# Attention's diagonal, output and state share as 64-weight-column matmuls on two output halves, output token-wise and then transposed

**Profiler page.** How to read it: one execution, slowest core, us unless ns; L and a number is a source line. 1 busy time by engine, 2 the same in 40 slices (tenths; PEclk the granted TensorE clock), 3 DMA queues, 4 the chain that set the end, 5 groups by cost and what they waited for, 6 DMA issues and landing times.

```text
span 1875.6 us, 31256 instructions
## 1 busy us (share of the span) xinstructions
PE 1734.7 (92%) x11304; PEld 1726.0 (92%) x11304; DVE 1364.2 (73%) x2516; ACT 825.9 (44%) x1618; POOL 266.5 (14%) x287
## 2 busy tenths in 40 slices
PE   0555699999999999999999999999999999999999
PEld 0545699999999999999999999999999999999999
DVE  7888887797877777877877877877877877842221
ACT  1454455454444444454444454454444454442222
POOL 3443431330110110110110110110110110100000
PEclk9787799999999999999999999999999999999999
DMA  3676598886775675666775675676775775567866
GB/s 67 193 221 183 179 366 305 294 314 198 208 203 178 190 217 174 198 207 190 208 204 176 188 226 174 191 207 187 210 209 173 189 225 181 169 186 223 249 220 218
DMA packets 154648, 389.04 MB, mean 207 GB/s; under 512 B 17024, under 2 KB 47744, under 8 KB 152192
## 3 DMA queue, kind: packets, MB, share of 16 engines
q1 hardware_dynamic: 154496, 387.04, 67.5%
HBM read 344.51 MB, written 42.47 MB: 206 GB/s over the span
## 4 chain that ended last, share of the span: by engine, by line
PE 73%; DVE 4%; issue 1%; ACT 0%; DMA 0%; DVEq 0%; ACTq 0%
PE ops L922 27%; PE hps L908 27%; PE sc L831 11%; PE yps L870 4%; PE sc L883 1%; DVE n_mw L586 1%; PE sc L820 1%; PE sc L845 1%; DVE K L654 0%; PE ops L940 0%; DVE A L669 0%; DVE turn L589 0%; DVE turn L590 0%; DVE U L589 0%; DVE hid L799 0%
## 5 line engine op out<-in xcount | busy, mean ns | idle before, releaser
L922 PE MATMUL ops<-wb,hid 128*128 128x384 f32 x3456 | 665.8, 339 | 7.2 <-DVE acc L750 3.1
L922 PEld LDWEIGHTS ops<-wb,hid 128*128 128x128 f32 x3456 | 596.5, 188 | 8.6 <-issue 8.2
L908 PE MATMUL hps<-xt,wa 128*128 128x384 f32 x2304 | 443.2, 336 | 4.5 <-DMA wa<-split 4.1
L831 PE MATMUL sc<-qx,K 128*128 128x128 f32 x2688 | 354.3, 289 | 71.3 <-ACT qx L428 33.4
L831 PEld LDWEIGHTS sc<-qx,K 128*128 128x128 f32 x2688 | 344.9, 204 | 74.7 <-ACT qx L428 42.9
L908 PEld LDWEIGHTS hps<-xt,wa 128*128 128x128 f32 x2304 | 401.6, 188 | 5.2 <-DMA wa<-split 4.6
L799 DVE TENSOR_TENSOR hid<-act_t,hid 128x384 fp32r<-128x384 f32 x384 | 212.6, 554 | 234.4 <-ACT act_t L510 164.5
L510 ACT ACTIVATE hid<-hps 128x384 fp32r<-128x384 f32 x256 | 125.5, 490 | 438.4 <-PE hps L908 438.1
L428 ACT ACTIVATE qx<-Q 64x512 f32<-64x512 f32 x336 | 213.8, 636 | 73.0 <-DVE Q L627 66.4
L908 PE MATMUL hps<-x2t,wa 128*128 128x384 f32 x1152 | 218.1, 336 | 1.4 <-issue 1.2
L669 DVE COPY_PREDICATED A<-masks,sc 128x512 f32<-128x512 int32 x168 | 149.6, 890 | 78.5 <-PE sc L831 78.4
(11 more groups left out here) (80 smaller groups left out, 1502.5 us busy)
## 6 DMA issues: line engine op xcount, KB each, us to landing
wa<-split SPq DMA_DIRECT2D x384, 384.0 KB, 3.8
wb<-split SPq DMA_DIRECT2D x384, 384.0 KB, 3.8
split<-w_split SPq DMA_DIRECT2D x48, 768.0 KB, 6.0
ins<-heads_in SPq DMA_DIRECT2D x48, 384.0 KB, 8.0
w_raw<-w SPq DMA_DIRECT2D x64, 192.0 KB, 4.6
vd<-values SPq DMA_DIRECT2D x24, 192.0 KB, 4.4
out<-acc SPq DMA_DIRECT2D x8, 576.0 KB, 3.4
w_raw<-w_in SPq DMA_DIRECT2D x16, 192.0 KB, 5.9
```

The lines of the kernel that those rows point to most:

```text
L831: mm = pe.matmul(sc[:, s % 2, cols], K[:, s % 2, pl, cols], qx[:, s % 2, pl, a].rearrange("p h t -> p (h t)"), start=(pl == 0), stop=(pl = ...
L908: mm = pe.matmul(hps[:, j % 2, 0:TB], w[:, a, k], x[:, c, k], start=(k + a + c == 0), stop=(k == KT_ - 1 and a == 1))
L922: mm = pe.matmul(ops[:, t, 0:DM], hid[:, j % RH, a, t * C:(t + 1) * C], wb[:, j % RB, c], start=first and a + c == 0, stop=last and a == 1)
```

**Starting point.**

| | before |
|---|---|
| median of three runs | 1878.85 us |
| the profiled execution's own time | 1877.36 us |
| its span in the trace | 1875.6 us |
| PE busy | 1734.7 us (92%) |
| DVE busy | 1364.2 us (73%) |
| ACT busy | 825.9 us (44%) |
| mean granted TensorE clock | 0.974 |
| chain that ended last, PE's share | 73% |
| PE waits before the diagonal (L820) | 27.3 us, 13.1 of it on POOL's qk, 14.1 on DVE's st |
| PE waits before transposing K (L845) | 25.3 us on DVE's A |

**Computes.**

```python
for t in range(S):                      # per batch and head
    new_re = ar * S_re - ai * S_im      # decay of token t, |a| clipped to 0.999
    new_im = ar * S_im + ai * S_re
    S_re, S_im = new_re + einsum('bhd,bhe->bhde', k[t], v[t]), new_im
    y[t] = einsum('bhd,bhde->bhe', q[t], S_re)
x = y as (3072, 384)
for e in range(4):                      # w1 384x1024, w2 1024x384
    out += p[:, e:e+1] * (relu(x @ w1[e]) @ w2[e])
h = out @ w_in                          # 384x2048
result = max(0.01 * h, h) @ w_out       # 2048x384
```

**Patch.** The output is formed with tokens on partitions: A and Q become the weights, 64 columns (tokens) at a time, for output partitions 0 to 63 and 64 to 127 (`TOKENS`), and the values and the state the moving operand, 48 and 96 columns wide. ACT copies the result to `y_tok`, TensorE transposes it back into `yps` (`turn_y`), and the rest goes on as before. The padded copy of the values (`vpad`) is gone, and the state's padding is narrower. The diagonal and the state share are also split into halves of 64 weight columns. The diagonal of the next chunk, the output and the share of this one are issued together ("z", step 12); the transposition of K moves from step 12 to 11, the merge m0 from the next chunk's step 0 to step 13, the state update from step 15 to 13. At J1 the order was s0, `transpose_acc`, s1, `mlp_in`; it becomes s1, `transpose_acc`, `mlp_in`.

```diff
-PE_AT = {0: ["s0", "s1"], 3: ["s2"], ... 10: ["s7"], 12: ["t"], 13: ["y"], 14: ["u"]}
+PE_AT = {0: ["s1"], 3: ["s2"], ... 10: ["s7"], 11: ["t"], 12: ["z"], 14: ["x"]}
-ACT_AT = {... 12: ["t"], 13: ["y", "+x1"], 14: ["+v", "+k0"], 15: ["s", "+x2"]}
+ACT_AT = {... 11: ["t"], 12: ["c"], 13: ["+x1"], 14: ["y", "s", "+k0"], 15: ["+x2"]}
-DVE_AT = {0: ["q1", "m0"], ... 12: ["+w"], 13: ["y"], 14: ["+q0", "+k0"], 15: ["s"]}
+DVE_AT = {0: ["q1"], ... 12: ["+w"], 13: ["+m0", "s"], 14: ["+q0", "+k0", "y"]}
+TOKENS = (slice(0, C // 2), slice(C // 2, C))
@@ ScalarE
-                elif what == "v":          # vpad <- vd, 48 columns at a pitch of 160
...
+                elif what == "c":
+                    act.wait_ge(y_done, n + 1)
+                    act.activation(y_tok[:], yps[:, 0:DM], ACT.Copy).then_inc(y_cpd, 1)
@@ VectorE, state: two operations of 64 partitions become one of 128
-                    dve.tensor_tensor(st[r], s_old[r], share, ALU.add).then_inc(s_rdy, 1)
+                    dve.tensor_tensor(st[:], s_old[:], share, ALU.add).then_inc(s_rdy, 2)
@@ TensorE, output
+                for a in range(NP):
+                    cols = slice(a * SPITCH, (a + 1) * SPITCH)
+                    if c:
+                        for pl in range(2):
+                            for o in TOKENS:
+                                pe.matmul(yps[o, cols], Q[:, c % 2, pl, a * C + o.start:a * C + o.stop], spad[:, pl, cols],
+                                          start=(pl == 0), stop=False)
+                    for h in (2 * a, 2 * a + 1):
+                        for o in TOKENS:
+                            mm = pe.matmul(yps[o, h * D:(h + 1) * D], A[:, h, o],
+                                           vd[:, c % 2, h * D:(h + 1) * D], start=(c == 0),
+                                           stop=(c == 0 or h % 2 == 1))
@@
+            def diagonal(n):
+                pe.wait_ge(qk_prod, n + 1)
+                pe.wait_ge(y_evd, floor(n - 1))
+                for a in range(NP):
+                    for o in TOKENS:
+                        mm = pe.matmul(yps[o, DM + 2 * a:DM + 2 * a + 2], qk[:, a * C + o.start:a * C + o.stop], heads[:], start=True, stop=True)
+                mm.then_inc(sc_done, 1)
+            def turn_y(n):
+                pe.wait_ge(y_cpd, n + 1)
+                if n + 1 < B * CB:
+                    pe.wait_ge(masked, (n + 1) * 8 + 1)
                 for k in range(KT_):
...
+                    mm = pe.transpose(yps[:, k * C:(k + 1) * C], y_tok[:, k * P:(k + 1) * P], ident[:])
+                mm.then_inc(y_turned, 1)
@@ share
-                        mm = pe.matmul(sc[:, pl, a * 2 * D:(a + 1) * 2 * D], kt[:, pl, a * C:(a + 1) * C],
-                                       vd[:, c % 2, a * 2 * D:(a + 1) * 2 * D], start=True, stop=True)
+                        for hf, o in enumerate(TOKENS):
+                            h = 2 * a + hf
+                            mm = pe.matmul(sc[o, pl, a * D:(a + 1) * D], kt[:, pl, a * C + o.start:a * C + o.stop],
+                                           vd[:, c % 2, h * D:(h + 1) * D], start=True, stop=True)
@@ phase
-                    for i, what in enumerate(PE_AT.get(j % SLC, []) if att else []):
-                        if moe and j == J1 and i == 1:
-                            transpose_acc(G)
+                    for what in PE_AT.get(j % SLC, []) if att else []:
                         attend(att[0], att[1] * CT + j // SLC, what)
                     if moe and j == J1:
-                        if not att:
-                            transpose_acc(G)
+                        transpose_acc(G)
                         mlp_in(G, j, moe[1])
```

More of the change, by code:

```diff
@@ L33 @@
 SLC = SL // CT
[L34 to L39, removed]
+SPITCH = 2 * D
+PE_AT = {0: ["s1"], 3: ["s2"], 4: ["s3"], 6: ["s4"], 7: ["s5"], 9: ["s6"], 10: ["s7"],
+         11: ["t"], 12: ["z"], 14: ["x"]}
 ACT_AT = {0: ["k1"], 1: ["n1"], 2: ["x3", "n2"], 4: ["k2", "x4"], 5: ["k3", "x5", "n3"], 6: ["x6", "n4"], 7: ["k4"],
-          8: ["x7", "k5"], 10: ["k6"], 12: ["t"], 13: ["y", "+x1"], 14: ["+v", "+k0"], 15: ["s", "+x2"]}
-DVE_AT = {0: ["q1", "m0"], 1: ["k1", "m1"], 2: ["+n1"], 3: ["q2", "m2", "+n2"],
+          8: ["x7", "k5"], 10: ["k6"], 11: ["t"], 12: ["c"], 13: ["+x1"], 14: ["y", "s", "+k0"], 15: ["+x2"]}
+DVE_AT = {0: ["q1"], 1: ["k1", "m1"], 2: ["+n1"], 3: ["q2", "m2", "+n2"],
           4: ["k2", "q3", "+n3"], 5: ["m3", "k3", "q4", "+n4"], 6: ["m4", "+n5"],
@@ L88, in program @@
         vd = sb("vd", [P, 2, DM])
-        vpad = sb("vpad", [P, H * VPITCH])
+        y_tok = sb("y_tok", [P, DM])
         A = sb("A", [P, H, C])
@@ L139, in program @@
         qk_prod = sem("qk_prod")
-        v_pad = sem("v_pad")
         q_rdy = sem("q_rdy")
@@ L153, in program @@
         y_done = sem("y_done")
+        y_cpd = sem("y_cpd")
+        y_turned = sem("y_turned")
         y_hi = sem("y_hi")
@@ L455, in attend @@
                         norm(*follower(b, c), int(what[1]))
-                elif what == "v":
[L457 to L460, removed]
+                elif what == "c":
+                    act.wait_ge(y_done, n + 1)
+                    act.activation(y_tok[:], yps[:, 0:DM], ACT.Copy).then_inc(y_cpd, 1)
                 elif c == CB - 1 and what in "ts":
@@ L468, in attend @@
                 elif what == "y":
-                    act.wait_ge(y_done, n + 1)
+                    act.wait_ge(y_turned, n + 1)
                     g = b * 2 + c // CT
@@ L522, in _ @@
                 norm(0, 0, step)
-            for what in ("x1", "k0", "v", "x2"):
+            for what in ("x1", "k0", "x2"):
                 attend(0, 0, what)
@@ L532, in _ @@
                 dve.memset(ins[32:64, half_].rearrange("p a b c -> p (a b c)"), 0.0).then_inc(gaps[half_], 1)
-            dve.memset(vpad[:], 0.0).then_inc(zeroed_v, 1)
             dve.memset(spad[:], 0.0).then_inc(zeroed_v, 1)
@@ L537, in _ @@
             dve.memset(heads[:], 0.0).then_inc(zeroed_v, 1)
-            dve.wait_ge(zeroed_v, 5)
+            dve.wait_ge(zeroed_v, 4)
             for hf in range(2):
                 dve.memset(heads[64 * hf:64 * hf + 64, hf:hf + 1], 1.0).then_inc(zeroed_v, 1)
-            dve.wait_ge(zeroed_v, 7)
+            dve.wait_ge(zeroed_v, 6)
             dve.memset(tiny[:], TINY).then_inc(zeroed_v, 1)
             dve.memset(turn[0][:, :, 1 + WIDTH:2 + WIDTH], 1.0).then_inc(zeroed_v, 1)
-            dve.wait_ge(zeroed_v, 9)
+            dve.wait_ge(zeroed_v, 8)
             dve.memset(p_sum[:], 0.0).then_inc(zeroed, 1)
@@ L660, in merge @@
                     dve.wait_ge(y_done, floor(n))
+                    dve.wait_ge(y_cpd, floor(n))
                 dve.wait_ge(sc_done, n * 8 + s + 1)
@@ L665, in merge @@
                     dve.copy_predicated(A[:], ident[:].unsqueeze(1).broadcast_to([P, H, C]).bitcast(I32),
-                                        sc[:, 0, 0:H].unsqueeze(2).broadcast_to([P, H, C])).then_inc(masked, 1)
+                                        yps[:, DM:DM + H].unsqueeze(2).broadcast_to([P, H, C])).then_inc(masked, 1)
                     return
@@ L689, in state @@
                 dve.wait_ge(u_done, n + 1)
[L690 to L693, removed]
-                        dve.tensor_tensor(st[r], s_old[r], share, ALU.add).then_inc(s_rdy, 1)
-                    else:
-                        dve.tensor_copy(st[r], share).then_inc(s_rdy, 1)
+                share = sc[:, :, 0:NP * D].rearrange("p s (a w) -> p s a w", a=NP)
+                if c:
+                    dve.tensor_tensor(st[:], s_old[:], share, ALU.add).then_inc(s_rdy, 2)
+                else:
+                    dve.tensor_copy(st[:], share).then_inc(s_rdy, 2)
             def attend(b, c, what):
@@ L801, in _ @@
             for what in ("n1", "n2", "n3", "n4", "n5", "n6", "u0", "u1", "u2", "u3", "u4", "u5", "n7",
-                         "d6", "d5", "d4", "d3", "d2", "d1", "d0", "w", "k0", "q0"):
+                         "d6", "d5", "d4", "d3", "d2", "d1", "d0", "w", "m0", "k0", "q0"):
                 attend(0, 0, what)
@@ L814, in scores @@
             def scores(n, b, c, s):
-                if s == 0:
-                    pe.wait_ge(qk_prod, n + 1)
+                if s == 1:
                     pe.wait_ge(s_rdy, floor(n * 2))
[L819 to L823, removed]
                 pe.wait_ge(qx_rdy, n * 14 + 2 * s)
@@ L850, in output @@
                 pe.wait_ge(masked, n * 8 + 8)
-                pe.wait_ge(v_pad, n + 1)
+                pe.wait_ge(v_ld[c % 2], (b * (CB // 2) + c // 2 + 1) * 16)
                 pe.wait_ge(q_rdy, n * 8 + 8)
@@ L854, in output @@
                 pe.wait_ge(y_evd, floor(n))
-                for k in range(KT_):
[L856 to L871, removed]
@@ L872, in output @@
-                mm.then_inc(y_done, 1)
+                for a in range(NP):
+                    cols = slice(a * SPITCH, (a + 1) * SPITCH)
+                    if c:
+                        for pl in range(2):
```

(15 more changed lines are left out.)

**Outcome.** New time over old: 0.9849, so faster.

The changed kernel takes 1849.56 us (median of four runs, 1848.33 to 1850.26) against 1878.2 us for the kernel before (median of four): a ratio of 0.9849, 95% interval 0.9836 to 0.9862, or 28.6 us less. Its profiled execution took 1850.26 us with a span of 1848.5 us.

The account below looks back on a forecast made before the run. It took TensorE's instructions to bound 21 of 24 chunks, VectorE's chain the first three. Output burst -19, order at J1 +11, first phase -4 sum to -12 us: 1866 us, range 1828 to 1890.

Parts of the forecast that it names:

- TensorE's instructions set the time beside the MLPs: From 200 to 1800 us TensorE is busy 1578 of 1600 us, so 21 of 24 chunks pay for every matmul.
- The weight load, not the moving side, set the old pace of about 0.1 us: Old diagonal: eight matmuls streaming only two columns still last 0.95 us, about 0.1 each, so the load sets the pace.
- Half the load, 0.053 us each, with the 96-column streams of the two halves overlapping: 6.0 us: Chunk-end burst: 112 instructions replace 68 (7.3 us); 6.3 us with y's transposes, saving 1.05 us in 18 chunks; 19 us altogether.
- if the halves also load side by side: Diagonal, output and share: loads of both halves overlap at some 0.03 us each, taking the time below 1830 us.
- TensorE loses about 11 us at the start of the second MLP: At J1, s1 ahead of the transposes leaves TensorE idle about 1.5 us in seven blocks: 11 us lost.
- Waits that a faster TensorE meets: TensorE reaching VectorE's results earlier: the forecast's sum has no term for this; only the J1 idling is counted.
- About 4 us from the first phase: First three chunks: s1 no longer waits behind the state update at the end of VectorE's list; 4 us gained.
- The other side: loads of 64 columns as dear as those of 128: Chunk-end burst: 112 instructions at 0.1 are 11.2 us, 4 us more per chunk, about 1960 us; chance of slower 0.20.
- The milder form, 0.07 us each: Same burst with 64-column loads only partly cheaper, 0.07 us each: the time ends near 1890 us.

**Why the change gained more than was predicted, and less than its matmuls saved.**

The main cause of the 28.6 us gained (1849.56 against 1878.2 us) is that matmuls with 64 weight columns whose outputs lie on partitions 0 to 63 and 64 to 127 in turn run side by side on TensorE, loads as well as streams. The evidence is the order alone: with all matmuls of one half issued before those of the other, the kernel took 1885.53 us instead of 1849.56, the burst of diagonal, output and share at a chunk's end 6.5 us instead of 3.79, and one instruction 0.055 to 0.085 us instead of 0.026 to 0.045. Twice 0.026 and twice 0.045 are about 0.055 and 0.085: each half keeps its own pace, and two go at once. Instruction by instruction, the changed kernel's diagonal at 976.71 us starts its matmuls in pairs 0.007 us apart, one pair every 0.058 us. With weights of 128 columns in the new schedule it took 1880.79 us, as much as before the change within 0.2%, so the new form of the output and the new places in the schedule together gained nothing. (In that kernel the shorter output saved 17 us of TensorE's work, and waits, a longer first phase and slower MLP matmuls took it back; the two parts were not run apart.)

This agrees with the Trainium skill, page "TensorE: Matmul & The Clock Gate", Part 3 on packing small matmuls, which says that small matmuls on different tiles of the array run concurrently. The same part says that a weight load overlaps matmuls in flight only where the row groups differ; here every load and every matmul uses all 128 rows, each matmul has a load of its own, and still the two halves together go at twice the pace of one, so the measurement decides.

Point by point:

- *TensorE's instructions set the time beside the MLPs.* Right in the main: VectorE's and ScalarE's work hardly changed (1364.2 to 1368.2 and 825.9 to 827.4 us), and the time followed TensorE's instructions and its waits.
- *The weight load, not the moving side, set the old pace of about 0.1 us.* Consistent with what was run: with one half at a time, half the weight columns cost about half (0.055 us with 48 moving columns, 0.058 with two). For 96 columns it no longer holds: those took 0.085 us on one half, so there the stream counts.
- *"Half the load, 0.053 us each, with the 96-column streams of the two halves overlapping: 6.0 us."* This is the step that failed. 0.053 us is about what neighbours on the same half cost. On alternating halves the loads overlap too, and the mean is 0.034 us: 3.79 us for the burst. The term stood at 19 us saved in 21 chunks, transposes of y included, and measured 63 us. The prediction had the right pitch only as an aside ("if the halves also load side by side, at some 0.03 us each, it goes below 1830"), and there the time was wrong: with 63 in place of 19 its sum gives 1822 us, 27 us too fast.
- *TensorE loses about 11 us at the start of the second MLP, because s1 no longer fills the gap.* Right in mechanism and size: 1.49 us in each of seven blocks, 10.4 us. With the transposition put back before s1 the kernel took 1842.19 us, 7.4 less. (The eighth block has no attention and had its wait before.)
- *Waits that a faster TensorE meets.* They were left out of the sum, and this is the second miss. A burst shorter by 3.5 us brings TensorE to its next meeting with VectorE that much earlier. The transposes of y waited 11.7 us in 14 chunks for m0, VectorE's merge of the next chunk's diagonal, a wait that the change itself put in front of them; with the slower burst of 6.5 us the same wait was 2.6 us. Moving only y's transposes one step later gave 1839.98 us, 9.6 less. K's transposition, which the change moved one step earlier, waited 4.9 us (moving it back was not tried). Beside the MLPs all of TensorE's waits together grew from 14.9 to 39.6 us, and the MLP's own matmuls took 15 us more, in part at handovers and at half clock. So of 63 us saved in instructions about 37 came back, and with 0.9 from the first phase the span was 27.1 us shorter.
- *About 4 us from the first phase.* It was 0.9 us: the first MLP matmul starts at 218.77 instead of 219.63 us. No row stood behind the 4 us; what held the first phase at its length was not tested.
- *The other side: loads of 64 columns as dear as those of 128.* Did not happen in any run: on one half they cost about half. The milder form, 0.07 us each, was also added up wrongly: by the prediction's own terms it ends near 1901 us (112 at 0.07 and the transposes are 0.9 us more in each of 18 chunks), not 1890.

**What to carry to other kernels.**

Where a matmul's pace is set by its weight load, split the weights into two halves of 64 columns with outputs on partitions 0 to 63 and 64 to 127, and issue the halves in turn: the order is worth as much as the split, here 36 us against 29 us gained in all. Then look again at each point where the shortened engine meets another one: in a kernel that fills one engine's waits with another's work, each block moved or shortened opens a gap, and the list of waits, compared before and after, names them with their size. Two such gaps, closed one at a time by moving one piece of work, were worth 7.4 and 9.6 us.

**What the runs showed of the hardware that was not expected.**

- A float32 matmul instruction of 128 rows and 64 weight columns costs 0.055 us behind another on the same half and 0.026 to 0.033 us when the halves alternate (48 moving columns); with 96 moving columns 0.085 and 0.045 us. With 128 weight columns the pace is 0.10 us for two moving columns and 0.12 for 96.
- The two halves do not wait for each other's turn in the program: with one half first, matmuls of both halves start within 0.01 us of each other where the order crosses over, and those of the first half that are left alternate with those of the second.
- From the last MLP matmul (128 weight columns) to the diagonal behind it took 0.27 us where the diagonal goes in 64-column halves, and 0.17 us where it has 128 weight columns.
- TensorE's granted clock fell from 1.00 (2.4 GHz) to half of it for one stretch each after idle times of 2.1, 2.8 and 4.2 us in the changed kernel and of 2.3, 2.3 and 2.9 us in the kernel before, but not after one of 1.8 us there or the 1.5 us waits at the start of the second MLP. The length of the last wait alone does not decide it: with one half first, a wait of 3.1 us was followed by no such stretch, and with weights of 128 columns in the new schedule one of 2.8 us was followed by none.
